# Attention steps in one row of fp32 matmuls ahead of w_in, with their transposes in the score bank

### Which function is being tuned?

```python
# q, k, v: (2, 8, 768, 64); keep = (key < 4) | (0 <= query - key < 128)
scores = (q @ k.T) / 8, masked with keep;  a = softmax(scores);  x = a @ v      # -> 1536 x 512
# rational MLP, w_in 512 x 2048, w_out 2048 x 512
h = x @ w_in
g = (a0 + a1*h + a2*h**2 + a3*h**3) / (1 + |b0|*|h| + |b1|*h**2 + 1e-6)
x2 = g @ w_out
# mixture of 8 experts, one per token, capacity 384, w1 512 x 1024, w2 1024 x 512
e = argmax(x2 @ w_gate);  gate = softmax(x2 @ w_gate)[e]
out[i] = gate[i] * (relu(x2[i] @ w1[e]) @ w2[e])     # where i is within the capacity of e
```

### What does the change do?

Four things change. (1) Scores, transposes and values of three successive steps now stand in one row at the head of an iteration, in the order values of s-2, transposes of s-1, scores of s; the values no longer stand behind the hidden block. (2) The transposes inside the main loop are written to columns 256 to 479 of the two score banks `sc_even` and no longer to `turned`. For this ACT copies them out before anything else in the iteration and after the scores behind them have ended, and VectorE's row maximum waits for that copy. (3) On VectorE the copies of the routing (`tail_out`) come ahead of the softmax division (`row_inverse`, `normalize`). (4) In the last stage the gathered rows of the second and third star chunks are transposed three and two iterations earlier, the first star hidden block comes ahead of the output product of the block before the last, the third star product is computed in two halves of 256 columns with results of their own, and the ranking of the table is taken out of `route_table` and put behind these results. The waits for star results count the halves; these lines are left out of the diff.

```diff
@@ -65,12 +65,16 @@
 WARM = (4, 1)
 SCORE_AT = {FIRST + 1 + k: 1 + k * (FB - 4) // (STEPS - FIRST - 2) for k in range(STEPS - FIRST - 1)}
-SCORE_AT.update({STEPS + k: FB - 1 + k for k in range(FIRST)})
-SCORE_AT.update({STEPS + FIRST + k: 2 * FB - 1 + k * FB // (STEPS - FIRST) for k in range(STEPS - FIRST)})
-TURN_AT = {s: at + 1 for s, at in SCORE_AT.items()}
 SCORE_AT[FIRST + 1] = 0
+SCORE_AT.update({STEPS + k: FB - 2 + k for k in range(FIRST)})
+SCORE_AT.update({STEPS + FIRST + k: 2 * FB - 2 + k * FB // (STEPS - FIRST) for k in range(STEPS - FIRST)})
 SCORE_OF = {at: s for s, at in SCORE_AT.items()}
-TURN_AT[FIRST] = 1
+LAST_SCORE = max(SCORE_OF)
+TURN_AT = {s: SCORE_AT.get(s + 1, LAST_SCORE + 1) for s in SCORE_AT}
+VALUE_AT = {s: SCORE_AT.get(s + 2, LAST_SCORE + 2 - (NS - 1 - s)) for s in SCORE_AT}
+VALUE_AT[NS - 2], VALUE_AT[NS - 1] = LAST_SCORE + 1, LAST_SCORE + 2
+VALUE_AT[FIRST], VALUE_AT[FIRST + 1] = 1, 2
+VALUE_OF = {at: s for s, at in VALUE_AT.items()}
 TURN_OF = {at: s for s, at in TURN_AT.items()}
 TAIL_AT = FB + LAG
@@ -83,7 +87,7 @@
 STAR_HIGH_AT = {LAST + 1: 0, LAST + 2: 1, LAST + 3: 2, LAST + 4: 3, LAST + 7: 4, LAST + 9: 5, LAST + 10: 8,
                 LAST + 11: 6, LAST + 12: 9, LAST + 13: 7, LAST + 14: 10, LAST + 15: 11}
 STAR_LOW_AT = {LAST + 2: 0, LAST + 3: 1, LAST + 4: 2, LAST + 5: 3, LAST + 8: 4, LAST + 15: 5}
-STAR_X_AT = {LAST + 8: 0, LAST + 13: 1, LAST + 15: 2}
+STAR_X_AT = {LAST + 8: 0, LAST + 10: 1, LAST + 13: 2}
 STAR_HIGH_ORDER = [*STAR_HIGH_AT.values(), 12, 13, 14, 15]
@@ -263,6 +267,21 @@
         return sc_odd if early(s) and s % 2 else sc_even
+    def turned_by(i):
+        return max((s for s, at in TURN_AT.items() if at <= i), default=FIRST)
+    def scored_by(i):
+        return max(s for s, at in SCORE_AT.items() if at <= i)
+    def turn_dst(s, h, k, w):
+        if s > FIRST:
+            return sc_even[0:w, h, KP + k * QT:KP + (k + 1) * QT]
+        j = h * len(chunks_of(s)) + k
+        return turn_bank(s)[0:w, j * QT:(j + 1) * QT]
     def turn_bank(s):
         return y_bank[0] if early(s) and s % 2 else turned
@@ -321,8 +340,16 @@
         at = c if c < SW else FB + c - SW
         return slice(at * CHUNK, (at + 1) * CHUNK)
-    def star_bank(j):
-        return (sc_odd[:, 0, :], turned[:], y_bank[2][:])[j]
+    def star_bank(j, c):
+        return y_bank[1][:] if c.start else (sc_odd[:, 0, :], turned[:], y_bank[2][:])[j]
+    def star_cols(j):
+        return [slice(0, DM)] if j < CE - 1 else [slice(0, DM // 2), slice(DM // 2, DM)]
+    def star_parts(j):
+        return sum(len(star_cols(m)) for m in range(j + 1))
     def x_bank(s):
...
@@ -810,24 +837,18 @@
         def turn(s):
-            dst = turn_bank(s)
-            if s >= 2:
-
-                if s <= FIRST:
-                    pe.wait_ge(pt_ready, s - 1)
-                else:
-                    pe.wait_ge(xlo_ready, s)
+            if 2 <= s <= FIRST:
+                pe.wait_ge(pt_ready, s - 1)
             if early(s):
                 pe.wait_ge(exp_ready, s + 1)
             else:
                 pe.wait_ge(p_ready, s - FIRST + 1)
-            j = 0
             for h in range(2):
                 for k, w in enumerate(chunks_of(s)):
                     c = slice(k * P, (k + 1) * P) if w == KC - P else slice(k * P, k * P + w)
-                    last = nc.tensor.transpose(dst[0:c.stop - c.start, j * QT:(j + 1) * QT], prob[0:QT, s % PROBS, h, c],
+                    last = nc.tensor.transpose(turn_dst(s, h, k, c.stop - c.start), prob[0:QT, s % PROBS, h, c],
                                                ident[0:QT, 0:QT])
-                    j += 1
             last.then_inc(pt_psum, 1)
         def values(s):
@@ -836,6 +857,9 @@
             if 2 <= s < FIRST - 1:
                 pe.wait_ge(xlo_ready, s - 1)
+            elif s > FIRST:
+                pe.wait_ge(xlo_ready, s)
             dst = out_bank(s)
             n = len(chunks_of(s))
             w = QT if n == 1 else P
@@ -1007,13 +1031,16 @@
             if j == 1:
                 pe.wait_ge(star_xlo, CE)
             x = slice(j * P, (j + 1) * P)
-            for f in range(FEB):
-                if j == 0:
-                    pe.wait_ge(star_hlo, f + 1)
-                    pe.wait_ge(star_low, SW + f + 1)
-                w = star_slot(SW + f)
-                last = three(star_bank(j), (hid_hi[:, f, x], hid_lo[:, f, x]), (w_hi[:, w], w_lo[:, w]), f == 0, f == FEB - 1)
-            last.then_inc(star_y, 1)
+            for c in star_cols(j):
+                for f in range(FEB):
+                    if j == 0:
+                        pe.wait_ge(star_hlo, f + 1)
+                        pe.wait_ge(star_low, SW + f + 1)
+                    at = star_slot(SW + f).start
+                    w = slice(at + c.start, at + c.stop)
+                    last = three(star_bank(j, c)[:, c], (hid_hi[:, f, x], hid_lo[:, f, x]), (w_hi[:, w], w_lo[:, w]),
+                                 f == 0, f == FEB - 1)
+                last.then_inc(star_y, 1)
         def turn_rows(chunk):
             pe.wait_ge(xg_in, chunk * 16 + 16)
@@ -1066,31 +1093,42 @@
             if s >= 2:
                 values(s - 2)
+        def bank_taken(i):
+            pe.wait_ge(max_ready, scored_by(i) + 1)
+            pe.wait_ge(pt_ready, turned_by(i) + 1)
         for i in range(NI):
-            if i in SCORE_OF:
-                if tail_slot(i - 1):
-                    tail_taken(*tail_slot(i - 1))
+            if i in VALUE_OF and i > 2:
+                values(VALUE_OF[i])
+            if i == 2:
                 scores(SCORE_OF[i])
-            if i in TURN_OF and i != 1:
                 turn(TURN_OF[i])
-            if i == 2:
-                values(TURN_OF[i])
+                values(VALUE_OF[i])
+            elif i in SCORE_OF or i in TURN_OF:
+                if i:
+                    bank_taken(i - 1)
+                for b in range(max(i - 2, 0), i):
+                    if tail_slot(b):
+                        tail_taken(*tail_slot(b))
+                if i in TURN_OF:
+                    turn(TURN_OF[i])
+                if i in SCORE_OF:
+                    scores(SCORE_OF[i])
             hidden(i)
             if i == 0:
                 turn(FIRST)
-            if i in TURN_OF and i != 2:
-                values(TURN_OF[i])
+            if i == 1:
+                values(FIRST)
             if i in STAR_X_AT:
                 star_turn(STAR_X_AT[i])
             if tail_slot(i):
-                if i in SCORE_OF:
-
-                    scores_taken(pe, SCORE_OF[i])
+                bank_taken(i)
                 tail(*tail_slot(i))
             if i >= LAG:
                 down(i - LAG)
+        star_hidden(0)
         down(NI - 2)
-        star_hidden(0)
         star_hidden(1)
         down(NI - 1)
         pe.wait_ge(g_ready, NI)
...
@@ -1162,8 +1200,14 @@
                 act.wait_ge(o_ready, s - 1)
             n = len(chunks_of(s))
             w = QT if n == 1 else P
-            nc.scalar.copy(prob_t[0:w, s % 2, 0:2 * n].rearrange("p j q -> p (j q)"),
-                           turn_bank(s)[0:w, 0:2 * n * QT]).then_inc(pt_ready, 1)
+            if s > FIRST:
+                act.wait_ge(s_ready, scored_by(TURN_AT[s]) + 1)
+                src = sc_even[0:w, :, KP:KP + n * QT]
+                nc.scalar.copy(prob_t[0:w, s % 2, 0:2 * n].rearrange("p (h k) q -> p h (k q)", h=2), src).then_inc(pt_ready, 1)
+            else:
+                nc.scalar.copy(prob_t[0:w, s % 2, 0:2 * n].rearrange("p j q -> p (j q)"),
+                               turn_bank(s)[0:w, 0:2 * n * QT]).then_inc(pt_ready, 1)
         def x_high(s):
             if early(s):
@@ -1276,10 +1320,10 @@
                 nc.scalar.activation(coef[:, AB:AB + 2], coef[:, 4:6], ACT.Abs).then_inc(coef_ready, 1)
         for i in range(NI):
+            if i in TURN_OF and i > 2:
+                out_of_psum(TURN_OF[i])
             if i >= 1:
                 reciprocal(i - 1)
-            if i in TURN_OF and i > 2:
-                out_of_psum(TURN_OF[i])
             if tail_slot(i) and tail_slot(i)[1] == 0:
                 x2_out(tail_slot(i)[0])
             if i in SCORE_OF and i:
@@ -1288,9 +1332,9 @@
                 x_high(FIRST)
             magnitude(i)
             if i == 0:
-                out_of_psum(FIRST)
-            if i in TURN_OF and i > 1:
-                x_high(TURN_OF[i])
+                exponent(SCORE_OF[i])
+            if i in VALUE_OF and i > 1:
+                x_high(VALUE_OF[i])
             if tail_slot(i):
                 G, n = tail_slot(i)
                 if 1 <= n <= GTILES:
@@ -1299,7 +1343,8 @@
                     route_exponent(G)
             numerator(i)
             if i == 0:
-                exponent(SCORE_OF[i])
+                sum_eps(SCORE_OF[i])
+                out_of_psum(FIRST)
             if i == 1:
                 out_of_psum(TURN_OF[2])
             if i >= 1:
...
@@ -1383,6 +1428,9 @@
```

(34 more changed lines are left out.)

### What does the profiler show before the change?

One profiled execution on the slowest core, in us unless ns is written; L12 is line 12 of the kernel. 1 busy time (PEld: TensorE's weight loads), 2 busy tenths in 40 slices (PEclk: granted clock), 3 DMA queues, 4 the chain that ended last, 5 costly groups with the idle time before them and its releaser, 6 DMA issues.

```text
span 437.6 us, 8452 instructions
## 1 busy us (share of the span) xinstructions
PE 424.8 (97%) x2690; PEld 341.7 (78%) x2691; DVE 346.3 (79%) x996; ACT 286.2 (65%) x740; POOL 263.6 (60%) x297
## 2 busy tenths in 40 slices
PE   8998999999999999999999999999999999999994
PEld 5666878777887777777777787877888888879873
DVE  3777987997887979899878869999877789863454
ACT  6997776777766766767777766656586576663300
POOL 6996678787876534544554534554589766468301
PEclk9999899999999999999999999999999999999999
DMA  7994235932123111112212212000163100003001
GB/s 217 355 311 137 66 98 163 326 98 67 48 63 113 51 60 48 40 57 60 59 40 91 57 32 71 12 1 1 49 207 132 48 23 3 1 25 122 0 25 50
DMA packets 30077, 37.52 MB, mean 86 GB/s; under 512 B 3536, under 2 KB 21968, under 8 KB 30032
## 3 DMA queue, kind: packets, MB, share of 16 engines
q1 hardware_dynamic: 29552, 35.39, 25.3%
q0 software_dynamic: 480, 1.57, 1.1%
HBM read 29.87 MB, written 7.08 MB: 84 GB/s over the span
## 4 chain that ended last, share of the span: by engine, by line
PE 82%; DVE 8%; issue 3%; POOL 2%; ACT 2%; SPq 1%; DMA 1%; POOLq 0%; DVEq 0%
PE sc_odd L789 30%; PE y L789 29%; PE sc_even L789 11%; PE turned L789 6%; PE turned L828 5%; PE sc_even L895 1%; DMA qk_spare<-ah 1%; DVE h_num L1459 1%; DVE h_num L1457 1%; DVE prob L1413 1%; DVE h_num L1449 1%; PE y L828 1%; DVE sc_odd L1443 1%; DVE h_den L1440 1%; ACT h_num L1215 1%
## 5 line engine op out<-in xcount | busy, mean ns | idle before, releaser
L668 POOL TENSOR_SCALAR h_den<-h_inv,coef 128x384 f32<-128x384 f32 x64 | 48.5, 758 | 128.2 <-ACT h_inv L1208 127.8
L789 PE MATMUL sc_odd<-x_hi,w_hi 128*128 128x384 f32 x256 | 90.9, 355 | 0.3 <-issue 0.3
L789 PE MATMUL sc_odd<-x_hi,w_lo 128*128 128x384 f32 x256 | 86.6, 338 | 0.0
L789 PE MATMUL sc_odd<-x_lo,w_hi 128*128 128x384 f32 x256 | 86.4, 337 | 0.0
L789 PE MATMUL y<-w_hi,g_hi 128*128 128x512 f32 x192 | 80.0, 417 | 0.9 <-POOL g_lo L676 0.9
L789 PE MATMUL y<-w_lo,g_hi 128*128 128x512 f32 x192 | 75.4, 393 | 0.0
L789 PE MATMUL y<-w_hi,g_lo 128*128 128x512 f32 x192 | 75.3, 392 | 0.0
L671 POOL TENSOR_TENSOR h_den<-h_den,h_inv 128x384 f32<-128x384 f32 x64 | 68.4, 1068 | 5.3
L676 POOL TENSOR_TENSOR g_lo<-h_num,g_hi 128x384 fp32r<-128x384 f32 x64 | 65.7, 1026 | 4.2 <-ACT g_hi L1225 4.2
L1197 ACT ACTIVATE h_inv<-h_den,coef 128x384 f32<-128x384 f32 x64 | 39.5, 616 | 42.1 <-POOL h_den L671 41.7
L1147 ACT ACTIVATE prob<-prob,neg_max 112x244 f32<-112x244 f32 (+1 forms) x112 | 53.1, 478 | 15.0 <-DVE neg_max L1392 14.9
(11 more groups left out here) (242 smaller groups left out, 821.5 us busy)
## 6 DMA issues: line engine op xcount, KB each, us to landing
qk<-ah SPq DMA_DIRECT2D x40, 178.0 KB, 2.4
stage<-wh SPq DMA_DIRECT2D x26, 256.0 KB, 3.4
vs<-ah SPq DMA_DIRECT2D x48, 128.0 KB, 2.8
sw<-w SPq DMA_DIRECT2D x16, 256.0 KB, 2.7
result<-zeros SPq DMA_DIRECT2D x1, 3072.0 KB, 13.7
x_dram<-x2s SPq DMA_DIRECT2D x12, 256.0 KB, 2.3
spare<-wh SPq DMA_DIRECT2D x6, 256.0 KB, 4.5
qk_spare<-ah SPq DMA_DIRECT2D x8, 178.0 KB, 4.3
```

The source lines that it names most:

```text
L668: nc.gpsimd.tensor_scalar(h_den[:, s], u, coef[:, AB + 1:AB + 2], coef[:, AB:AB + 1], ALU.mult, ALU.add).then_inc(lin_ready, 1)
L789: return nc.tensor.matmul(dst, lhsT, rhs, start=start, stop=stop)
```

### How fast was the old version?

| | |
|---|---|
| median of three executions | 439.95 us (438.58 to 440.31) |
| the profiled execution | 439.39 us, span 437.6 us |
| PE busy | 424.8 us, 97% |
| PEld busy | 341.7 us, 78% |
| DVE busy | 346.3 us, 79% |
| ACT busy | 286.2 us, 65% |
| POOL busy | 263.6 us, 60% |
| mean granted clock of TensorE | 0.994 of full speed |
| chain that ended last | PE 82%, DVE 8%, issue 3%, POOL 2%, ACT 2% |

### What happened to the run time?

The kernel now needs 9.5% more time.

The changed kernel takes 481.56 us (median of four, 480.65 to 482.04) against 439.67 us (median of four), a ratio of 1.0946 with a 95% interval of 1.0899 to 1.0993. It is 42 us slower where 6 us less were forecast. The granted clock is 0.994 of full speed in both profiles, so the clock is no part of it. Of seven executions of the kernel before that were taken beside the first four experiments, one was in the slow state and took 446.72 us where the others took 438.28 to 440.34, so a time taken once can be some 7 us too long.

A forecast was written before the change was run, and what follows sets the result against it. TensorE, busy 97% of the span, was taken to bound the kernel. Terms 6.0 + 1.2 + 0.9 - 2 = 6.1 us took 439.95 to a forecast of 434.0 us, range 430.0 to 440.0.

The forecast's parts named there:

- strongest way to slower: Copy, reciprocal, refinement, division loop outlasts an iteration: 36 waits of 0.4 us, 14 us, about 446 us; slower 0.13.
- TensorE bounds the kernel: TensorE is busy 97% of the span; only shortening its own row counts, as long as softmax keeps up.
- A slack of 1.3 us covers the later softmax: In plain iterations, output matmuls and values of 0.54 us before the transposes leave about 1.3 us for a later division.
- The division takes what it took: Unstated assumption that the softmax division on VectorE keeps its length; the prediction gives only its end, 202.09 us.
- The copy of 0.53 us makes softmax 1 us later: ACT's copy, now ahead of reciprocal and row maximum, delays softmax by perhaps 1 us.
- 30 islands of fp32 work at 0.2 us, 6.0 us, and six more, 1.2 us: On TensorE, joining values removes 30 of 39 fp32 islands, 6.0 us; about six transposes-only iterations lose theirs, 1.2 us.
- 2 us of new waits in routing iterations: Where routing loads VectorE, new waits are allowed 2 us in all, subtracted from the gain.
- The wait of 0.9 us for g_lo near the end is filled: The star block put ahead of the wait for g_lo fills it, gaining 0.9 us.

The follow-up runs named there:

- the first four experiments: Kernel before's attention schedule restored, x_low ahead of division, GpSimd held back, values behind hidden block, each against the changed kernel: 443.76, 464.51, 462.47, 461.03 us.

### Why was the forecast wrong?

The forecast was 434 us, six less than before, and the kernel took 481.56 us, 42 more. The direction was wrong. The main cause is a closed loop of waits: the values, now at the head of the iteration, wait for x_low, the VectorE operation that empties their PSUM bank, and x_low stands behind the softmax division, which itself waits for the scores that stand behind the values. The forecast had named a loop over the copy, the reciprocal, the refinement and the division as its strongest way to slower, with a wait of 0.4 us in each of 36 iterations. It did not have the values and x_low in it, and the wait was three times as long: 1.2 us in each of 31 iterations.

- *TensorE bounds the kernel.* True before (97% busy), not after (89%). The iteration became a loop through three engines: values, transposes and scores on TensorE, the copy and the reciprocal on ACT, refinement, quotient and division on VectorE, then x_low, and the next values. In the iteration looked at it takes 7.52 us where iterations took 6.05 us, and in 31 iterations TensorE stands still for x_low, 37.2 us in all. This is the main cause of the 42 us. With the old attention schedule put back, and the other parts of the change kept, the kernel took 443.76 us.
- *A slack of 1.3 us covers the later softmax.* This step failed, in two places. First, it counted the 0.54 us of the values as time in which the division could still run. But the values need their PSUM bank, which x_low of the step before has to have read, and x_low stands behind the division on VectorE. So the values cannot start before the division is over, and they lengthen the loop. With x_low put ahead of the division alone, the kernel took 464.5 us, 17 us less; with the values alone put back behind the hidden block, 461.0 us. Second, the division was taken at its old length.
- *The division takes what it took.* The forecast assumed this without saying so. It went from a mean of 0.68 us to 1.21 us, and 25 of 39 took 1.3 us or more. All 25 start 0.17 to 0.20 us after GpSimd has begun a product of two SBUF tensors that takes 1.00 us. With GpSimd's product held back until the division was done, 36 of 39 divisions took 0.67 us or less and none over 0.89 us, and the kernel took 462.5 us, 19 us less, although a wait was added. The Trainium skill, page "SBUF — State Buffer", section "Who interferes with whom", states that a VectorE instruction with two SBUF inputs contends with a GpSimd instruction that reads SBUF. Its section "SBUF: two separate sides" states that whichever starts first keeps the port for its whole length while the other is blocked. The division reads `prob` and `row_inv` from SBUF, and the traces agree: where it starts first it takes 0.67 us and the product 1.29 us, and where the product starts first and has 0.82 us left, the division takes 1.35 us, 0.68 us longer. In the profiles of the two kernels and of the six that were run beside them, 178 divisions of 488 elements start 0.17 us or more behind the start of a GpSimd operation and at least 0.15 us before its end. Every one of them takes 0.67 us and what is left of that operation, less 0.13 to 0.17 us; so the block is full but for about 0.15 us in which the two records overlap.
- *The copy of 0.53 us makes softmax 1 us later.* About right: measured from the first hidden matmul, the reciprocal starts 1.2 us later and the division 0.8 us later in the iterations shown. But the copy also moved VectorE's row against GpSimd's, into the collision. With the copy put back behind the reciprocal alone, 6 divisions took 1.3 us or more instead of 25 and the kernel took 463.4 us, 18 us less. These gains overlap and are no sum: x_low first and GpSimd held back together gave 450.7 us, 30.8 us less, where 36.1 us would be their sum.
- *30 islands of fp32 work at 0.2 us, 6.0 us, and six more, 1.2 us.* This term was nearly nothing. The handovers do vanish, 0.20 us of each iteration. But in the joined row the transposes take 0.53 us where they took 0.37 us, and the first hidden matmul 0.28 us where it took 0.25 us. The values take 0.54 us in both places. Measured where nothing waits, attention and handovers take 2.66 us an iteration, and took 2.68 us before.
- *2 us of new waits in routing iterations.* Too low. The routing copies ahead of the division, with the old attention schedule, make the transposes wait 7.2 us where it was 1.8 us, mostly behind divisions that ran into a GpSimd product. That kernel took 443.8 us, 4.5 us more than before, the 0.9 us won at g_lo included.
- *The wait of 0.9 us for g_lo near the end is filled.* It is, in the changed kernel as in the one with the old attention schedule. Too small to matter.

What stays open is how the last 7 us divide that remain between 450.7 us (both edits) and 443.8 us (old attention schedule); the trace of the first shows 4.6 us of waits for the division, 2.4 us for g_lo and 2.0 us for the row maximum, but no run took them away one by one. What the last stage is worth by itself was not run either, nor were the transposes put back into `turned` with the joined row kept.

### What carries over to other kernels?

Before work is joined to save TensorE handovers, write down the closed loop of waits that it makes, from an engine back to itself, with every in-order neighbour in it (here x_low behind the division), and compare its length with TensorE's work of one iteration: slack that a step has is gone when the step itself waits for the same thing. An operation with two SBUF inputs on VectorE is to be priced with what GpSimd runs at that moment, since a shift of a few tenths of a microsecond decides which of the two waits; if the VectorE one is in the loop, a wait on GpSimd can be worth more than it costs. And the time of an fp32 group is to be read in the order in which it will stand, since its neighbours change it, and in a row where nothing waits, since a wait of up to 0.2 us can be missing from the list of waits.

### What was not expected of the hardware?

```profile
95.19 0.66 POOL L668 TENSOR_SCALAR h_den<-h_inv,coef 128x384 f32<-128x384 f32 x1
95.46 0.90 DVE L1413 TENSOR_TENSOR prob<-prob,row_inv 112x488 f32<-112x488 f32 x1
```

At 201.36 us it had 0.22 us left and the division took 0.73 us. With 0.15 to 0.17 us left, the division took its 0.67 us.

Four fp32 transposes took 0.37 us to the next group when hidden matmuls stood behind them, and 0.53 us when scores did, which write to the same PSUM bank. Which of the two, the kind of the next matmuls or the bank, makes the difference was not tried.
